# The first blocks of a fused attention and mixture-of-experts kernel, issued in another order

**Trace summary.** The page is one execution under the profiler, slowest core; times in us unless marked ns, Lnnn a source line. Parts: engine busy times, 40 slices in busy tenths (PEclk is TensorE's granted clock), DMA queues, the critical chain, the costliest instruction groups (busy, mean ns, idle before and its releaser), DMA issues.

```text
span 692.9 us, 19646 instructions
## 1 busy us (share of the span) xinstructions
PE 670.4 (97%) x6624; PEld 577.4 (83%) x6625; DVE 457.5 (66%) x824; ACT 349.1 (50%) x825; POOL 229.0 (33%) x480
## 2 busy tenths in 40 slices
PE   8898989999999999999999979999999999999996
PEld 7777889899989989989988767888888888788885
DVE  4776678777777767767816548645867676677542
ACT  5755556656656656664425427224454445454220
POOL 0323134644411111121120444444453434445341
PEclk9999999999999999999999999999999999999999
DMA  9915866786675566552246598954979797974432
GB/s 347 386 40 191 279 183 193 219 237 206 168 216 147 172 197 179 152 140 77 63 126 196 171 249 221 245 137 95 277 203 278 205 286 204 237 182 110 100 97 57
DMA packets 81312, 129.35 MB, mean 187 GB/s; under 512 B 11950, under 2 KB 47662, under 8 KB 81136
## 3 DMA queue, kind: packets, MB, share of 16 engines
q1 hardware_dynamic: 56016, 87.85, 42.4%
q0 software_dynamic: 9408, 24.07, 11.5%
q10 hardware_dynamic: 15840, 16.78, 10.9%
HBM read 80.02 MB, written 14.09 MB: 136 GB/s over the span
## 4 chain that ended last, share of the span: by engine, by line
PE 85%; issue 3%; DVE 3%; DMA 3%; ACT 2%; ACTq 1%; SPq 1%; POOL 0%; DVEq 0%; POOLq 0%
PE banks L1475 77%; PE banks L1525 4%; PE banks L1494 2%; DMA v_sb<-v_win 2%; DMA x_quads<-xs 1%; DVE slots_hi_lo L1415 1%; DMA prob_quads<-prob 1%; ACT prob L755 1%; PE banks L1641 1%; ACTq L872 1%; DVE e_sb L1095 0%; PE banks L1665 0%; DVE uT_lo L1071 0%; ACT e_sb L784 0%; DVE hmax L1088 0%
## 5 line engine op out<-in xcount | busy, mean ns | idle before, releaser
L1475 PE MATMUL banks<-slots_hi_lo,rT_hi 128*128 128x512 f32 x464 | 143.3, 390 | 0.3 <-issue 0.3
L1475 PE MATMUL banks<-slots_hi_lo,xsT_hi 128*128 128x512 f32 x464 | 125.0, 391 | 5.2 <-issue 4.0
L1475 PEld LDWEIGHTS banks<-slots_hi_lo,xsT_hi 128*128 128x128 f32 x464 | 86.4, 188 | 25.3 <-issue 7.7
L1475 PEld LDWEIGHTS banks<-slots_hi_lo,rT_hi 128*128 128x128 f32 x464 | 86.8, 188 | 18.9 <-issue 1.1
L1475 PE MATMUL banks<-slots_hi_lo,rT_lo 128*128 128x512 f32 x232 | 90.3, 389 | 0.0
L1475 PE MATMUL banks<-wout_hi,uT_hi 128*128 128x264 f32 x384 | 81.3, 293 | 2.0 <-ACT x L818 1.7
L1475 PE MATMUL banks<-wout_lo,uT_hi 128*128 128x264 f32 x384 | 78.4, 285 | 0.0
L1475 PE MATMUL banks<-wout_hi,uT_lo 128*128 128x264 f32 x384 | 78.1, 285 | 0.0
L668 POOL DMA_DIRECT2D x_quads<-xs x108 | 61.1, 571 | 38.4 <-DMA xs<-x_rows,rows_now 32.5
L1475 PE MATMUL banks<-slots_hi_lo,xsT_lo 128*128 128x512 f32 x232 | 71.4, 389 | 0.0
L1275 DVE TENSOR_TENSOR rT_lo<-banks,rT_hi 128x1024 fp32r<-128x1024 f32 x29 | 35.5, 1224 | 51.7 <-ACT rT_hi L883 49.5
(11 more groups left out here) (180 smaller groups left out, 1195.6 us busy)
## 6 DMA issues: line engine op xcount, KB each, us to landing
raw_w<-experts SPq DMA_DIRECT2D x112, 256.0 KB, 4.2
r_quads<-r_sb ACTq DMA_DIRECT2D x104, 128.0 KB, 4.4
v_sb<-v_win SPq DMA_DIRECT2D x24, 512.0 KB, 5.8
k_sb<-k_win SPq DMA_DIRECT2D x22, 512.0 KB, 4.0
u_quads<-u_sb SPq DMA_DIRECT2D x88, 128.0 KB, 3.3
x_quads<-xs POOLq DMA_DIRECT2D x108, 64.0 KB
x_rows<-x SPq DMA_DIRECT2D x24, 264.0 KB, 2.1
q_sb<-q_t SPq DMA_DIRECT2D x24, 256.0 KB, 3.3
```

What stands on the lines that cost most here:

```text
L1475: ins = mm(o, lhs, rhs(part, k, n), start=(k == first and lhs is not None and part == 0 and parts == (0, 1)), stop=(k == final and parts = ...
```

**Starting point.**

| what | value |
|---|---|
| median of 3 runs | 692.99 us (692.84 to 693.49) |
| profiled execution, its own time | 694.7 us |
| span in its profile | 692.9 us |
| TensorE matmul busy | 670.4 us (97%) |
| TensorE weight load busy | 577.4 us (83%) |
| VectorE busy | 457.5 us (66%) |
| ScalarE busy | 349.1 us (50%) |
| GpSimd busy | 229.0 us (33%) |
| mean granted TensorE clock | 0.998 of full speed |
| chain that ended last, PE's share | 85% |

**Reference program.**

```python
# windowed attention: 4 batches, 8 heads, 768 tokens, head size 64
for c in range(nc):                    # chunks of 32 queries
    # keys: 8 memory keys and 16 + 32 + 8 tokens around the chunk
    scores = scale * np.matmul(q_c, k_full.transpose(0, 1, 3, 2))
    scores = scores - np.max(scores, axis=-1, keepdims=True)
    a = np.exp(scores)
    a = a / (np.sum(a, axis=-1, keepdims=True) + 1e-09)
    out[:, :, c_start:c_end] = np.matmul(a, v_full)
# x: 3072 x 512
h = x @ w_in                           # 512 -> 1024
e = np.exp(h - h_max)
solu = h * e / (np.sum(e, axis=-1, keepdims=True) + 1e-09)
ln = (solu - mu) / np.sqrt(var + 1e-06) * g_ln
y = ln @ w_out                         # 1024 -> 512
# top-1 of 8 experts for every token, each relu(y @ w1[e]) @ w2[e], times two gates
```

**Patch.** Nothing is computed otherwise; instructions are issued in another order on four engines, all in the first six blocks. On SyncE the load of block 1's queries goes behind the load of block 0's values. On TensorE the scores of block 2 go behind the last two parts of block 0's first dense product, and the scores of block 5 behind block 3's first dense product. On ScalarE `scale_y` of block 0 goes ahead of block 2's centring and squaring, and the exponentials of block 5 are issued in two halves, with `scale_y` of block 1 between them and `exp_h` of block 3 ahead of them. VectorE's list is reordered to fit.

```diff
@@ SyncE
             sp.dma_start(consts_bf[:, first_masks], const_bf_in[:, first_masks]).then_inc(first_masks_s, 16)
-            sp.dma_start(q_sb[1][:, :, :].rearrange("p a n -> p (a n)"), q_in[1, :, :]).then_inc(load_s[1], 16)
             sp.dma_start(consts[:, :], const_in).then_inc(const_in_s, 16)
             load_v(At(0, 0))
+            sp.dma_start(q_sb[1][:, :, :].rearrange("p a n -> p (a n)"), q_in[1, :, :]).then_inc(load_s[1], 16)
             load_v(At(0, 1))
@@ ScalarE
             exp_h(At(0, 2))
             high_u(At(0, 1))
+            scale_y(At(0, 0))
             centre_h(At(0, 2))
             square_u(At(0, 2))
-            scale_y(At(0, 0))
             high_x(At(0, 3))
             exp_units(At(0, 4))
             high_u(At(0, 2))
-            exp_units(At(0, 5))
+            exp_h(At(0, 3))
+            exp_units(At(0, 5), range(0, NU // 2))
             scale_y(At(0, 1))
-            exp_h(At(0, 3))
+            exp_units(At(0, 5), range(NU // 2, NU))
             high_x(At(0, 4))
@@ VectorE
             dve.wait_ge(mask_in_s, 32)
+            h_max(At(0, 0))
             mask_scores(At(0, 2))
-            h_max(At(0, 0))
             top_scores(At(0, 2))
+            weigh_h(At(0, 0))
             low_x(At(0, 1))
-            weigh_h(At(0, 0))
             centre_h(At(0, 0))
@@ VectorE
             low_u(At(0, 1))
+            turn_p(At(0, 3))
             mask_scores(At(0, 4))
-            turn_p(At(0, 3))
             top_scores(At(0, 4))
             low_x(At(0, 3))
             copy_logits(At(0, 0))
             weigh_probs(At(0, 4))
-            mask_scores(At(0, 5))
-            top_scores(At(0, 5))
             turn_u(At(0, 2))
             low_u(At(0, 2))
             turn_p(At(0, 4))
             h_max(At(0, 3))
-            weigh_probs(At(0, 5))
+            mask_scores(At(0, 5))
+            top_scores(At(0, 5))
             weigh_h(At(0, 3))
             low_x(At(0, 4))
+            weigh_probs(At(0, 5))
             copy_logits(At(0, 1))
@@ TensorE
             product_in(At(0, 0), range(1, 2))
-            scores(At(0, 2))
             product_in(At(0, 0), range(2, 3))
             product_in(At(0, 0), range(3, 4))
+            scores(At(0, 2))
             probs_turn(At(0, 1), prob_start)
@@ TensorE
             product_out(At(0, 1), range(2, HALF))
+            product_in(At(0, 3), range(KD))
             scores(At(0, 5))
-            product_in(At(0, 3), range(KD))
             product_out(At(0, 1), range(HALF, KF))
```

**Predicted.** The prediction took TensorE, busy 97% of the span, to bound the whole kernel. Its stall terms, 4.3 - 2.0 + 2.2 = 4.5 us more, gave 697.3 us, range 691.8 to 701.5.

**Effect.** Change in run time: +1.6%.

| | before | changed |
|---|---|---|
| median | 693.24 us (4 runs, 692.84 to 693.99) | 704.10 us (4 runs, 702.35 to 706.98) |
| ratio | | 1.0162, 95% interval 1.0138 to 1.0186 |
| profiled execution, its own time | 694.7 us | 704.65 us |
| span in its profile | 692.9 us | 703.0 us |
| mean granted TensorE clock | 0.998 | 0.985 |

The kernel became slower by 10.9 us in the medians and by 10.1 us in the profiled executions. From here on, times of single stretches are read from the profiled executions.

What follows compares the result with a forecast made beforehand.

Steps and rivals of the forecast that it cites:

- the sign: Whole kernel: slower, chance 0.75; faster 0.16; within 0.2% 0.09.
- 4.3 us lost by the swap of the two loads: Opening: block 1's queries land near 13.6, so attention of block 0 could start at 18.1 instead of 13.82.
- 2.0 us gained by issuing block 2's scores later and block 0's row maximum and weighing earlier: First blocks: the 0.72 us stall closes, and most of what stood before block 1's product at 29.66.
- 2.2 us by which attention of block 5 would start late besides: Ahead of attention of block 5: the 2.38 us stall grows, leaving its start about 2 us later than it was.
- one put at nothing: Products at half clock behind the late part's stalls: the prediction's sum has no term for them.
- The late step: Block 5's scores 4 to 5 us later, probabilities weighed later; the 2.38 us stall at 88.39 grows; 2.2 us lost.
- the two gains of 0.9 and 1.47: Earlier scaling of block 0's result takes 0.9 of 1.73 us; block 3's product fills 1.47 us; both eaten later.
- perhaps more: Added to the 4.3 us loss in the opening, unsized: six idle microseconds may lower the granted clock.

Runs made afterwards that it cites:

- the early part: Block 2's scores behind block 0's products, VectorE's list to fit, block 0's result scaled before block 2's centring; alone against the kernel before: 691.71 us, ratio 0.9995.

**Why the prediction had the sign right and the size wrong.**

697.3 us were predicted (range to 701.5), 704.1 measured, against 693.2 before. By itself the late part of the change (block 5's scores and the new lists of VectorE and ScalarE behind them) costs about 9 us, the swap of the two loads about 6.

- **The main cause: block 5's probabilities leave late, because the new lists of VectorE and ScalarE hold them, above all by the mask, which now stands behind block 4's transpose and block 3's row maximum.** That the lists cost, and not TensorE's order, is shown: the two new lists of VectorE and ScalarE, with TensorE's order left as it was, took 701.8 us against 693.1; TensorE's new order with block 5's mask left ahead of those two operations and ScalarE's old list took 693.4. How much each step inside the lists costs is read from the traces. In the changed kernel the scores were done at 71.85 and the mask began at 74.39, behind the transpose (72.34) that waited for a transfer. After that, ScalarE's list puts the scaling of block 1's result between the halves of the exponentials (77.21 to 77.79), and VectorE's list puts the weighing (80.23) behind the low part of block 4's attention, 1.2 us after the last exponential ended at 79.0. From the end of the scores to the transfers it was 9.7 us, against 6.0 in the kernel that kept the mask ahead; of the 3.7 us between them 2.5 are the wait for the mask, 0.6 the scaling and 0.6 the longer wait for the weighing. The transfers of the probabilities went out at 81.52 instead of 73.68, those of block 3's u behind them, and attention of block 5 waited for these. They also took longer to land, 6.5 us for the last instead of at most 4.3 in the kernel before; with which load they coincided stands in the last section.

- **The same lists also held the scaling of block 1's result.** It stands on ScalarE behind the first half of block 5's exponentials, and so behind the late mask. Block 2's second product waited 2.03 us for it, where it had not waited, and then ran at half clock: its first half took 4.6 us (78.07 to 82.68) instead of 3.1 (73.45 to 76.56). Between attention of blocks 4 and 5 the changed kernel lost 5.48 us: 2.03 of this stall, 1.5 of the clock behind it, 1.87 by which the stall ahead of attention of block 5 grew (2.38 to 4.25).

- **The steps that failed.** The forecast added up 4.3 us lost by the swap of the two loads, 2.0 us gained by issuing block 2's scores later and block 0's row maximum and weighing earlier, and 2.2 us by which attention of block 5 would start late besides: 4.5 us. The two profiles show +5.4, -0.6, +3.2 (-0.81 - 1.50 + 5.48) and, behind the start of attention of block 5, 2.1 more: 10.1 us. The step that failed most is one put at nothing: products at half clock behind the stalls of the late part. They took 1.5 us behind the scaling stall and 2.1 us further on (1.11 behind the stall of 4.25 us, 1.0 at the first expert tiles). The late step itself had the right transfers in it but too few waits: it let the whole loss appear in the stall ahead of attention of block 5, which would have had to grow by 4.6 us (2.2 and the two gains of 0.9 and 1.47 that it was to eat). That stall grew by 1.87 us; 2.03 us stood ahead of block 2's second product, where the forecast had no wait. And the growth was set against one reading of the last stall, 2.38 us. In two other kernels with the old late lists it measured 0.61 and 0.58 us, so that reading overstates the old stall and understates what the new lists cost: between attention of blocks 2 and 5 a kernel with the late part alone took 56.35 us and one with the late lists left as they were 49.99, a cost of 6.4 us with the closed stall of 1.47 already taken off.

- **The swap of the two loads was foreseen with its mechanism, and the term was mis-sized:** 4.3 us were put in, 5.4 us are in the trace (attention of block 0 at 19.21 instead of 13.82), and the kernel with the swap alone took 698.7 us against 692.4. Queries of block 1 landed near 13.5, as reckoned, instead of near 8.2. What was left as "perhaps more" is the clock: TensorE stood idle from 7.7 to 13.64, the granted clock fell to 0.54 and 0.50, and the 30 filler products behind the scores, which the transposes have to wait for, took 2.90 us instead of 1.85. The Trainium skill, page "DMA: Bandwidth & Descriptors", section "Queues, rings and completion order", says that each transfer engine takes the queues it has work for in turn. By that rule, a load moved back behind a large one on SyncE's queue waits for that load and for ScalarE's share meanwhile; the landing at 13.5 agrees.

- **The gain of 2.0 us from block 2's scores and block 0's row maximum did not come.** The stalls named did close (0.72 and 1.27 us). In place of them came 0.5 us for GpSimd's part of the weights and 2.02 us in the middle of attention of block 1, where the traces point to a late instruction fetch (last section), and alone that part and the earlier scaling gave a ratio of 0.9995 (0.9968 to 1.0023). In the changed kernel 0.57 us of it is seen.

- **The 0.9 us of the earlier scaling of block 0's result and the 1.47 us ahead of block 5's scores came as predicted** in their own stretches (0.81 and 1.50 us). Closing 1.47 us was worth nothing in itself: where the scores kept their new place and the mask stayed ahead of block 4's transpose, the kernel was as fast as before (ratio 0.9999, 0.9975 to 1.0022), since the wait moved to attention of block 4 (0.76 us) and of block 5 (1.06 us).

- The parts do not add up: about 6.3 us for the swap alone and 9.0 for the late part alone (by the medians) make more than the 10.9 us of both with the early part. Taking the swap out of the whole gave back only about 3.5 us by the ratios (1.0162 to 1.0112), with 1 to 6 us left open by their intervals. Its profile shows where: 5.1 us earlier at attention of block 0, 3.3 us earlier at that of block 2, with a longer stall inside attention of block 1 and a lower granted clock in between.

**What to carry to other kernels.**

Before an operation is moved back in one engine's list, follow what it feeds: here a mask of 0.7 us, moved behind two operations, delayed the transfers that TensorE needed two blocks later. A load that is moved behind a big one in its queue pays not the time of one issue but the transfers that now stand before it: here it landed 5.3 us later. Ahead of the first products TensorE waits for that, and slower filler products behind the idle time come on top. A stall read once from one execution is a weak base for a sum when a transfer stands in its chain; the same stall measured between 0.6 and 2.4 us here. When transfers leave later, look also at which other engine's load they then meet.

**What the runs showed of the hardware that was not expected.**

- Attention of block 1 stops behind the 51st of its 64 products with "issue" as the reason, at the same product of the list in all kernels in which it is seen: 0.33 us in the kernel before, 0.36, 0.56 and 0.63 in kernels with the old early part, and 1.34, 1.74 and 2.02 in the three with the new one. TensorE comes to it earlier there, and the stall takes back most of that. The page "Runtime: NRT & Kernel Launch" of the Trainium skill, section "Instruction fetch mechanics", says that a sequencer fetches its instructions in blocks of 16 KiB over a DMA queue of its own. A fetch that lands late among transfers at 400 GB/s would look like this, and the traces agree. In each of the eight, one packet of 16 KB on the instruction queue ends shortly before TensorE goes on: at 25.23 and 26.52 us in the kernel before, at 31.33 and 32.60 in the changed one, and 1.3 to 1.5 us lie between the two in every kernel. With the swap alone, which pauses there for 0.3 us, it is 30.89 and 32.24. The packet starts 0.8 to 1.3 us before attention of block 1 in the five kernels with the old early part and 0.0 to 0.5 us after its start in the three with the new one. The trace does not say whose instructions they are, and no run moved the fetch. The queue in the kernel before, 24.1 to 25.3 us, and in the changed one, 30.2 to 31.4 us (packets, MB, share of the 16 transfer engines):

```profile
q8 instruction: 1, 0.02, 5.5%
...
q8 instruction: 1, 0.02, 5.6%
```

- The same four transfers of block 3's u took at most 3.6 to 4.3 us from issue to landing in the four kernels with the old late lists, and at most 6.5, 6.5, 6.3 and 6.0 us in the four in which they left late. What they met there is GpSimd's load of 512 KB of expert weights: in the four late ones it was issued 1.1 us after the first of the four transfers, ahead of the last of them, in the other four 4.2 to 4.5 us after the first, behind all of them. Eight traces agree on this; no run moved that load alone. GpSimd's issue in the kernel before and in the changed one, where the four transfers start at 77.20 and at 84.06:

```profile
81.65 0.62 POOL L618 DMA_DIRECT2D stage<-experts  x1 [0.76 <-POOL rstd L600]
...
85.19 0.62 POOL L618 DMA_DIRECT2D stage<-experts  x1 [0.76 <-POOL rstd L600]
```

- Behind the stalls of 5.94, 2.03 and 4.25 us in the changed kernel the granted clock stood at or near 0.5, half speed, for 3 to 6 us of work. The length of a stall alone does not say whether that happens. The stall at the first expert tiles was 3.00 us in the kernel before and left the clock at 1.00, and 2.55 us in the changed kernel, where it fell. Inside attention of block 1 a stall of 2.02 us left it at 1.00 and one of 1.74 us, in another kernel, was followed by 0.50.
